# Streaming each matmul's columns from four quarters of its tile in turn

### What does this kernel compute?

```python
w = softmax(weight)                                  # 8 heads x 7 taps
conv[b, s] = sum over k of w[head, k] * x_pad[b, s + k]   # per channel, 24 channels a head
h = conv @ moe_w_in;   g = max(0.01 * h, h);   y = g @ moe_w_out
h = y @ moe2_w_in
g = where(h >= 1, h, where(h <= -1, 0, (h + 1)**2 / 4))
out = g @ moe2_w_out                                 # 8192 x 192
```

### Which lines change?

Every product reads its moving operand through `in_turn`: column 4b + a of what is streamed is column 128a + b of the tile, so neighbouring columns lie 128 elements (512 bytes) apart, and the columns come from the four quarters in turn. Results are written to PSUM in the order of streaming, so their columns are rotated in order; after the four products of the two layers, even tokens stand in the first half of the columns and odd tokens in the second. The 6 stores of a tile write them to their places with a pattern that has one dimension more, and the last copies of ScalarE put the last tile in token order. Weight tiles, their loads, the number of matmuls and the work of the other engines' elementwise instructions are as before.

```diff
--- before.py
+++ after.py
-    out_rows = out.rearrange("(g r) d -> r g d", r=Q)
+    out_tiles = out.rearrange("(n g r h) d -> n r h g d", g=GROUPS // 2, r=Q, h=2)
...
+        def rows_of(y):
+            return y.rearrange("r (h g c) -> r h g c", h=2, c=Q)
...
+        def columns_of(half):
+            return acc_main[1][:].rearrange("p (h l) -> p l h", h=2)[:, half * P:(half + 1) * P]
+        def tokens_of(half):
+            return conv_main[:].rearrange("p (l h) -> p l h", h=2)[:, half * P:(half + 1) * P]
...
-                    sp.dma_start(out_rows[:, bass.ds(group, GROUPS), Q * q:Q * (q + 1)],
-                                 src.rearrange("r (g c) -> r g c", c=Q)).then_inc(stored, 16)
+                    sp.dma_start(out_tiles[bass.ds(tile, 1), :, :, :, Q * q:Q * (q + 1)], rows_of(src)
+                                 ).then_inc(stored, 16)
...
+            def in_turn(tile):
+                return tile.rearrange("p (a b) -> p b a", a=4)
...
-                    nc.tensor.matmul(h[:], w_main[l][top, 0, cols], op_hi[l][b][top, :], start=True, stop=False)
+                    nc.tensor.matmul(h[:], w_main[l][top, 0, cols], in_turn(op_hi[l][b][top, :]), start=True, stop=False)
...
-                w, hi, lo = w_out[l][top, k], g_hi[k % SLOTS][top, :], g_lo[k % SLOTS][top, :]
+                w, hi, lo = w_out[l][top, k], in_turn(g_hi[k % SLOTS][top, :]), in_turn(g_lo[k % SLOTS][top, :])
...
-                w, hi, lo = w_out[l][:, c], hi_of(n, c)[:], lo_of(n, c)[:]
+                w, hi, lo = w_out[l][:, c], in_turn(hi_of(n, c)[:]), in_turn(lo_of(n, c)[:])
...
-                part = slice(half * 2 * P, (half + 1) * 2 * P)
-                nc.scalar.copy(conv_main[:, part], acc_main[1][:, part]).then_inc(last_copied, 1)
+                nc.scalar.copy(tokens_of(half), columns_of(half)).then_inc(last_copied, 1)
```

More of the change, by code:

```diff
@@ L299, in lo_of @@
             return op_lo[LEAKY][c % 2] if ends(n, c) else g_lo[c % SLOTS]
-        def last_rows(q):
-            return out_rows[:, (TILES - 1) % 2 * (S // Q) + S // Q - GROUPS:2 * (S // Q), Q * q:Q * (q + 1)]
+        def rows_of(y):
+            return y.rearrange("r (h g c) -> r h g c", h=2, c=Q)
         def last_tokens(half):
@@ L346, in store @@
             def store(t, b, pos):
-                group = b * (S // Q) + pos * GROUPS
+                tile = b * (S // T) + pos
                 sp.wait_ge(y_main_ready, t + 1)
@@ L382, in _ @@
             for q in range(P // Q, D // Q):
-                sp.dma_start(last_rows(q), y_edge[Q * q - P:Q * (q + 1) - P, :].rearrange("r (g c) -> r g c", c=Q)
-                             ).then_inc(stored, 16)
+                sp.dma_start(out_tiles[TILES - 1, :, :, :, Q * q:Q * (q + 1)],
+                             rows_of(y_edge[Q * q - P:Q * (q + 1) - P, :])).then_inc(stored, 16)
             sp.wait_ge(first_tokens_ready, 1)
             sp.dma_start(last_tokens(0), y_tokens[0]).then_inc(stored, 16)
-            sp.wait_ge(stored, 16 * (STORES * TILES - LOADS + 2) + 1)
+            sp.wait_ge(stored, 16 * (STORES * TILES - P // Q + 2) + 1)
         @block.gpsimd
@@ L499, in top_first @@
                         pe.wait_ge(g_ready, k - SLOTS + 1)
-                    nc.tensor.matmul(h[:], w_main[l][top, 0, cols], op_hi[l][b][top, :], start=True, stop=False)
+                    nc.tensor.matmul(h[:], w_main[l][top, 0, cols], in_turn(op_hi[l][b][top, :]), start=True, stop=False)
                 elif i == 1:
-                    nc.tensor.matmul(h[:], w_main[l][top, 0, cols], op_lo[l][b][top, :], start=False, stop=False)
+                    nc.tensor.matmul(h[:], w_main[l][top, 0, cols], in_turn(op_lo[l][b][top, :]), start=False, stop=False)
                 elif i == 2:
-                    nc.tensor.matmul(h[:], w_main[l][top, 1, cols], op_hi[l][b][top, :], start=False, stop=False)
+                    nc.tensor.matmul(h[:], w_main[l][top, 1, cols], in_turn(op_hi[l][b][top, :]), start=False, stop=False)
                 else:
-                    done = nc.tensor.matmul(h[:], w_edge[l][top, i - 3, cols], op_edge[l][b][top, :],
+                    done = nc.tensor.matmul(h[:], w_edge[l][top, i - 3, cols], in_turn(op_edge[l][b][top, :]),
                                             start=False, stop=False)
@@ L517, in bottom_first @@
                     pe.wait_ge(hidden_top_made, CHUNKS * n + c + 1)
-                    nc.tensor.matmul(h[:], w_main[l][bottom, 0, cols], op_hi[l][b][bottom, :], start=False, stop=False)
+                    nc.tensor.matmul(h[:], w_main[l][bottom, 0, cols], in_turn(op_hi[l][b][bottom, :]), start=False, stop=False)
                 elif i == 1:
-                    nc.tensor.matmul(h[:], w_main[l][bottom, 0, cols], op_lo[l][b][bottom, :], start=False, stop=False)
+                    nc.tensor.matmul(h[:], w_main[l][bottom, 0, cols], in_turn(op_lo[l][b][bottom, :]), start=False, stop=False)
                 elif i == 2:
-                    nc.tensor.matmul(h[:], w_main[l][bottom, 1, cols], op_hi[l][b][bottom, :], start=False, stop=False)
+                    nc.tensor.matmul(h[:], w_main[l][bottom, 1, cols], in_turn(op_hi[l][b][bottom, :]), start=False, stop=False)
                 elif i == 3:
@@ L526, in bottom_first @@
                         pe.wait_ge(op1_ready, n + 1)
-                    done = nc.tensor.matmul(h[:], w_edge[l][bottom, 0, cols], op_edge[l][b][bottom, :],
+                    done = nc.tensor.matmul(h[:], w_edge[l][bottom, 0, cols], in_turn(op_edge[l][b][bottom, :]),
                                             start=False, stop=last)
@@ L533, in bottom_first @@
                         pe.wait_ge((op1_top_ready, op2_top_ready)[l], t + 1)
-                    nc.tensor.matmul(h[:], w_edge[l][bottom, 1, cols], op_top[l][b][bottom, :],
+                    nc.tensor.matmul(h[:], w_edge[l][bottom, 1, cols], in_turn(op_top[l][b][bottom, :]),
                                      start=False, stop=True).then_inc(hidden_ready, 1)
@@ L584, in bottom_second @@
                 last = c == CHUNKS - 2
-                w, hi, lo = w_out[l][bottom, k], g_hi[k % SLOTS][bottom, :], g_lo[k % SLOTS][bottom, :]
+                w, hi, lo = w_out[l][bottom, k], in_turn(g_hi[k % SLOTS][bottom, :]), in_turn(g_lo[k % SLOTS][bottom, :])
                 edge, main = acc_edge[a], acc_main[a]
@@ L608, in whole_edge @@
                 last = c == CHUNKS - 1
-                w, hi, lo = w_out[l][:, c, P:2 * P], hi_of(n, c)[:], lo_of(n, c)[:]
+                w, hi, lo = w_out[l][:, c, P:2 * P], in_turn(hi_of(n, c)[:]), in_turn(lo_of(n, c)[:])
                 pe.wait_ge(g_hi_ready, CHUNKS * n + c + 1)
```

### Where does the old version spend its time?

The page is one execution under the profiler, slowest core; times in us unless marked ns, Lnnn a source line. Parts: engine busy times, 40 slices in busy tenths (PEclk is TensorE's granted clock), DMA queues, the critical chain, the costliest instruction groups (busy, mean ns, idle before and its releaser), DMA issues.

```text
span 1122.2 us, 25759 instructions
## 1 busy us (share of the span) xinstructions
PE 1117.6 (100%) x9758; PEld 1102.8 (98%) x9758; DVE 897.8 (80%) x1512; ACT 799.1 (71%) x1476; POOL 53.8 (5%) x86
## 2 busy tenths in 40 slices
PE   9999999999999999999999999999999999999998
PEld 8889999999999999999999999999999999999998
DVE  7888877788778887788878888887788877888665
ACT  6878677586775857768577675866758677686786
POOL 7451000000000000000000000000000000000000
PEclk9999999999999999999999999999999999999999
DMA  6330100101001010010100101010010100100001
GB/s 143 103 76 2 27 4 2 30 2 29 2 1 30 1 30 1 3 28 1 29 1 11 21 1 30 1 15 16 1 30 1 26 6 1 30 1 15 1 1 29
DMA packets 112872, 21.95 MB, mean 20 GB/s; under 512 B 104048, under 2 KB 112752, under 8 KB 112752
## 3 DMA queue, kind: packets, MB, share of 16 engines
q1 hardware_dynamic: 110192, 19.81, 9.6%
q10 hardware_dynamic: 2560, 0.52, 0.2%
HBM read 14.02 MB, written 6.29 MB: 18 GB/s over the span
## 4 chain that ended last, share of the span: by engine, by line
PE 100%; DVE 0%; ACT 0%; issue 0%
PE hidden L506 11%; PE hidden L500 7%; PE hidden L504 7%; PE hidden L502 7%; PE acc_main L570 7%; PE acc_main L574 7%; PE acc_main L572 7%; PE acc_edge L564 7%; PE acc_edge L561 7%; PE acc_main L602 3%; PE acc_main L600 3%; PE acc_main L598 3%; PE hidden L520 3%; PE hidden L522 3%; PE hidden L518 3%; PE hidden L527 3%
## 5 line engine op out<-in xcount | busy, mean ns | idle before, releaser
L786 ACT CAST g_hi<-g 128x512 fp32r<-128x512 f32 x510 | 299.5, 618 | 267.2 <-PE acc_main L602 198.5
L1090 DVE TENSOR_TENSOR g_lo<-g,g_hi 128x512 fp32r<-128x512 f32 x510 | 335.1, 690 | 93.9 <-ACT g_hi L786 89.1
L1084 DVE SCALAR_TENSOR_TENSOR g<-hidden,pre 128x512 f32<-128x512 f32 x256 | 176.7, 690 | 101.5 <-ACT pre L774 96.1
L506 PE MATMUL hidden<-op_edge,w_edge 64*128 64x512 f32 x768 | 255.8, 386 | 0.0
L518 PE MATMUL hidden<-op_hi,w_main 64*128 64x512 f32 x512 | 197.9, 387 | 0.0
L500 PE MATMUL hidden<-op_hi,w_main 64*128 64x512 f32 x512 | 197.9, 386 | 0.0
L522 PE MATMUL hidden<-op_hi,w_main 64*128 64x512 f32 x512 | 197.9, 386 | 0.0
L527 PE MATMUL hidden<-op_edge,w_edge 64*128 64x512 f32 x512 | 197.7, 386 | 0.0
L520 PE MATMUL hidden<-op_lo,w_main 64*128 64x512 f32 x512 | 197.7, 386 | 0.0
L502 PE MATMUL hidden<-op_lo,w_main 64*128 64x512 f32 x512 | 197.7, 386 | 0.0
L504 PE MATMUL hidden<-op_hi,w_main 64*128 64x512 f32 x512 | 197.7, 386 | 0.0
(11 more groups left out here) (143 smaller groups left out, 2784.8 us busy)
## 6 DMA issues: line engine op xcount, KB each, us to landing
x_in<-in_x_dram SPq DMA_DIRECT2D x65, 64.0 KB, 2.2
out_dram<-y_main SPq DMA_DIRECT2D x60, 64.0 KB, 1.8
stage<-in_moe_w_out_dram SPq DMA_DIRECT2D x16, 192.0 KB, 2.9
x_in_edge<-in_x_dram SPq DMA_DIRECT2D x66, 32.0 KB, 1.9
stage<-in_moe_w_in_dram SPq DMA_DIRECT2D x32, 64.0 KB, 2.4
out_dram<-y_edge SPq DMA_DIRECT2D x32, 64.0 KB, 1.8
stage<-in_moe_w_in_dram SPq DMA_DIRECT2D x15, 128.0 KB, 2.4
x_in<-in_x_dram ACTq DMA_DIRECT2D x3, 64.0 KB, 3.3
```

The lines of the kernel that those rows point to most:

```text
L506: done = nc.tensor.matmul(h[:], w_edge[l][top, i - 3, cols], op_edge[l][b][top, :], start=False, stop=False)
L786: nc.scalar.copy(hi_of(n, c)[:], g[c % SLOTS][:]).then_inc(g_hi_ready, 1)
L1090: nc.vector.tensor_tensor(lo_of(n, c)[:], g[c % SLOTS][:], hi_of(n, c)[:].bitcast(F32), ALU.subtract).then_inc(g_lo_ready, 1)
```

### How long did it take before?

| what | before |
|---|---|
| time, median of 3 runs | 1123.27 us |
| span of the profiled execution | 1122.2 us |
| TensorE matmul (PE) busy | 1117.6 us, 9758 matmuls |
| weight load (PEld) busy | 1102.8 us, overlapping PE |
| VectorE (DVE) busy | 897.8 us (80%) |
| ScalarE (ACT) busy | 799.1 us (71%) |
| granted TensorE clock | 1.00 in each stretch that was read |
| DMA share of the 16 engines, 200 to 1000 us | 0.08 |
| result stores of 64 KB, issue to landing | 1.8 us, median |

### What was expected?

TensorE was taken to bound the kernel, busy 1117.6 of 1122.2 us. About 4880 steps losing 13 ns each make 65 us; a gain of 35 us, a bit over half, gave 1088 us, range 1060 to 1140.

### Faster or slower?

Run time went up by 24.6%.

The kernel after the change takes 1399.79 us, the median of 4 runs (1398.23 to 1400.99), against 1123.16 us before (4 runs, 1122.88 to 1124.24): 1.2458 times as long, 95% interval 1.2441 to 1.2476. That is 276.6 us more.

The account below looks back on a forecast made before the run.

Parts of the forecast that it names:

- what bounds the kernel and how its time is summed: Whole kernel: TensorE, busy 1117.6 of 1122.2 us, sets the time; 9758 matmuls in two streams make about 4880 steps.
- the stores and the end: Stores off the path except the last; at the end, ScalarE's 0.65 us for two copies may grow by some tenths.
- the 13 ns of loss per step: Each TensorE step takes 227 ns where 512 columns need 213; contention excluded, leaving operand reading or a fixed start cost.
- a fixed cost of each start: At each matmul's start: the alternative source of the 13 ns; if it holds, the change alters nothing.
- the whole loss: Over all TensorE steps: 4880 x 13 = 65 us; hiding all of it would give about 1058 us.
- the likeliest case: In the matmuls' operand reading: four quarters in turn hide a bit over half of the loss, gaining 35 us.
- The strongest rival: In operand reading: columns 512 bytes apart take two cycles each, 427 ns a step, about 2100 us; slower side's chance 0.30.
- Its small version: In operand reading: a small penalty of 5 ns a step, giving 1148 us; slower side's chance 0.30.

### Why was the prediction wrong?

The forecast was a gain of 35 us to 1088 us; the kernel became 276.6 us slower. The main cause is the order in which each matmul reads its columns: taken from the four quarters in turn, 512 columns take 283.1 ns in place of 226.4 ns, in the stretch from 200 to 600 us. The 9758 matmuls run as two streams side by side, so 4880 steps follow each other, and 4880 times 56.6 ns is 276 us. With the tile's own order of reading put back and the new stores kept, the kernel took 1123.01 us, against 1122.96 before on the same chip.

**Right: what bounds the kernel and how its time is summed.** TensorE was called the whole path, two streams with about 4880 steps. It is, before and after (busy 1117.6 of 1122.2 us, then 1393.9 of 1399.3), and the steps times the change of pace give the result to within a microsecond.

**Right: the stores and the end.** They were put off the path, but for some tenths of a microsecond, which were to come from strided writes of ScalarE's last copies. It is the reads of these copies that the change strides, their writes stay in order, and the two copies take 0.65 us before and after. From the last matmul's start to the end of the span it is 4.6 us in place of 4.5. A store lands after 2.2 us in place of 1.8, and the kernel with the new stores alone is as fast as before.

**Right, but left open between two: where the 13 ns of loss per step lie.** The prediction took 213 ns as the floor of 512 columns at 2.4 GHz, the level of the granted clock of 1.00, and put the 13 ns above it on the operand's reading or on a fixed cost of each start. (4880 steps of its unrounded 13.3 ns are the 65 us that it gave as the whole loss.) Most of it is reading: with columns taken from the two halves in turn a step is 216 ns and the kernel takes 1076.17 us, so 10.6 of the 13 ns go with the order alone. The step that leaves is 2.5 ns above the floor. The Trainium skill, page TensorE: Matmul & The Clock Gate, section "Back-to-back issue gap", gives N / 2.4 + 2.5 ns, 216 ns for 512 columns, for an isolated matmul at the high clock, and about 131 ns in a running stream of weight loads and matmuls. The two halves' trace agrees with the first figure, though its matmuls run in such a stream; no run here comes near the second.

**Wrong: that four places in turn hide this loss.** The failing step is "I take the likeliest case as a gain of a bit over half of the loss". Those 35 us are about 7 ns less a step; the step grew by 56.6 ns. No row of the profile priced a strided read: the forecast passed from a loss that may lie in the reading to four places that read better, without a measured order beside the tile's own. The loss did give way to another order, but to two places, not to four. In nanoseconds a step: 226 in the tile's own order, 216 with two places, 283 with four, 486 with eight. With four the reading does not merely fail to win the 13 ns, it becomes the limit, 70 ns above the floor. Why two places help and four hurt stays open, as told below.

**Near the mark: the way to the other side.** The strongest rival had each column cost two cycles because it shares no fetch with the one before, 427 ns a step and about 2100 us, which lay far outside the stated range of 1060 to 1140. Its small version, 5 ns a step and 1148 us, lay outside it too, so the range held neither of the prices named for the slower side, though that side had a chance of 0.30. Orders near the rival's 427 ns exist: columns 8 bytes apart took 452 ns (2226.29 us), 16 bytes apart 459 ns (2259.5 us), from eight places 486 ns (2389.41 us). The quarters come to about a quarter of the way from the tile's own order to these. The rival's reason does not hold: from the two halves, too, each column shares no 16 bytes with the one before, and a step takes 216 ns.

**What is ruled out as the reason for the 283 ns.** Contention with the second stream or the other engines: at the end, where single whole-height matmuls run nearly alone, a step is 284 ns. The returns of the pattern's inner dimension, and the distance of the jumps: two halves jump twice as far and return twice as often at 216 ns. The order of the quarters, and the length of the inner dimension: 0, 2, 1, 3, with an inner dimension of two columns as the two halves have, gives 283 ns as well. The Trainium skill, page SBUF — State Buffer, section "Door 1: The DMA port swizzle", says that consecutive accesses to one 16-byte line run at full rate and each change of line is penalised. The runs do not agree: with two halves every column changes the line, at 216 ns, and with columns 8 bytes apart two successive columns share each line, at 452 ns.

**What stays open.** How the reading works inside was not settled. One rule sorts all orders of single columns, by how many columns later the stream comes to a column's neighbour in the tile: up to 2 it is fast, at 4 slower, from 8 on about half as fast.

| order of reading | neighbour comes after | step | time |
|---|---|---|---|
| the tile's own | 1 column | 226 ns | 1123.01 us |
| two halves; two neighbouring quarters | 2 | 216 ns | 1076.17; 1076.16 us |
| four quarters; the same as 0, 2, 1, 3 | 4 | 283 ns | 1399.79; 1398.03 us |
| eight eighths | 8 | 486 ns | 2389.41 us |
| 16 bytes apart | 128 | 459 ns | 2259.5 us |
| 8 bytes apart | 256 | 452 ns | 2226.29 us |

It would fit a reading that fetches neighbouring columns together and can use the second one only if it is wanted soon. That rule was made after these runs and was not put to a test of its own. It does not say why the tile's own order is 10.6 ns slower than two places. Runs of four columns it does not settle either: three of four neighbours come at once there and the fourth comes 5 columns later from two places, 13 later from four, and a step takes 250 ns and 268 ns.

### What carries over to other kernels?

On a kernel that is bound by matmuls, compare the distance between starts with the columns divided by the clock (here 512 / 2.4 GHz, 213 ns); what lies above can be the reading of the moving operand, and then the order of its columns is worth a trial. Price each order by itself before building on it: among orders of the same 512 columns of rounded float32 (`fp32r` in the profile) the step went from 216 to 486 ns, and neither the stride nor the number of places alone tells which it will be. Here, alternating single columns between two places was the fast one, and four places turned a saving of 47 us into a loss of 277 us.

### What did the runs show that was not expected?

- The tile's own, contiguous order is not the fastest way to read float32 columns in this kernel: two places in turn take 216 ns a step against 226.4 ns, whether they lie 512 or 1024 bytes apart. With the two halves the kernel gains 46.8 us of the 52 us that 4880 steps of 10.6 ns make, and the chain that ended last begins to show the other engines:

```profile
PE 94%; ACT 2%; DVE 2%; issue 1%; DVEq 0%; ACTq 0%
```

- A stride of 8 bytes, every second column, halves the pace of a matmul (452 ns), about as much as one of 16 bytes (459 ns).
- Places that are left after four columns cost although each 16 bytes are read once and in one go: 250 ns with two places, 268 ns with four.
- Stores of pieces of the same size, with one more dimension in their pattern, land after 2.2 us in place of 1.8. The kernel with the new stores and the tile's own order of reading shows 2.2 us too, so it is the stores' own pattern and not the slower matmuls:

```profile
out_dram<-y_main SPq DMA_DIRECT2D x60, 64.0 KB, 2.2
```
